# Attention ahead of two mixtures: one subtraction moved from VectorE to GpSimd, another moved ahead in VectorE's order

### Which function is being tuned?

```python
q_bits = (np.einsum('bhsd,dk->bhsk', q, proj) > 0)      # 6 bits, the same for k
mask = q_bucket[:, :, :, None] == k_bucket[:, :, None, :]
scores = np.where(mask, scale * np.matmul(q, k.transpose(0, 1, 3, 2)), -1e9)
attn = np.exp(scores - np.max(scores, axis=-1, keepdims=True))
attn = attn / (np.sum(attn, axis=-1, keepdims=True) + 1e-09)
x = np.matmul(attn, v)                                  # 1536 tokens x 512
# then for each token: relu(x @ w1[e]) @ w2[e] times its gate, e = argmax(x @ w_gate)
# then: xn = rmsnorm(x); (silu(xn @ w_gate) * (xn @ w_val)) @ w_out
```

### What does the change do?

The low part of q of pairs 2 to 7 is computed by GpSimd, in the even heads, between `value_low(h + 1)` and the low part of tile 4 of the probabilities, and no longer by VectorE at the end of the even heads. The low part of v transposed of pairs 3 to 7 stays on VectorE, in the same odd heads, but comes ahead of `value_sum_rows(h)` and not behind the signs. For pairs 0 to 2 that part stays where it was. The semaphores are the same.

```diff
                 if h == NH - 1:
                     first_split(2)
+                p = h // 2 + 2
+                if h == hash_slot(p) and 2 < p < PAIRS:
+                    vt_low(p)
                 value_sum_rows(h)
                 dve.wait_ge(exp_done, UNITS * h + 2 * DVE_TILE + 2)
                 V.tensor_tensor(probs_lo[h % 2][:, DVE_TILE, :], probs[h % 2][:, DVE_TILE, :],
                                 probs_up[h % 2][:, DVE_TILE, :], ALU.subtract).then_inc(plo_dve_ready, 1)
-                p = h // 2 + 2
                 if h == hash_slot(p) and p < PAIRS:
                     signs(p)
-                    vt_low(p)
-                if h and h % 2 == 0 and h // 2 + 1 < PAIRS:
-                    query_low(h // 2 + 1)
+                    if p == 2:
+                        vt_low(p)
...
+            def query_low(p):
+
+                pool.wait_ge(hashed, p + 1)
+                G.tensor_tensor(pair_up[p % 2][:, 0, :], pair_in[p % 2][:, 0, :], pair_up[p % 2][:, 0, :], ALU.subtract)\
+                    .then_inc(q_lo_ready, 1)
+
...
                 if h + 1 < NH:
                     value_low(h + 1)
+                if h and h % 2 == 0 and h // 2 + 1 < PAIRS:
+                    query_low(h // 2 + 1)
                 if h == NH - 2:
                     first_split(0)
                 for t in range(DVE_TILE + 1, T):
                     low_part(h, t)
```

### What does the profiler show before the change?

How to read it: one execution, slowest core, us unless ns; L and a number is a source line. 1 busy time by engine, 2 the same in 40 slices (tenths; PEclk the granted TensorE clock), 3 DMA queues, 4 the chain that set the end, 5 groups by cost and what they waited for, 6 DMA issues and landing times.

```text
span 627.8 us, 14274 instructions
## 1 busy us (share of the span) xinstructions
PE 559.3 (89%) x5880; PEld 455.7 (73%) x5892; DVE 411.2 (65%) x693; ACT 337.4 (54%) x569; POOL 385.6 (61%) x239
## 2 busy tenths in 40 slices
PE   1789999999999958699999999557999999999995
PEld 0257666666676658699999999545888888888884
DVE  6678888899888578344444446677888555555551
ACT  1156555565555543285666668647665655465542
POOL 5097697787877956989999798502222432234223
PEclk9999999999999987899999999976999999999999
DMA  5976768558647924997777779960000010001001
GB/s 151 252 182 157 166 152 199 121 145 218 127 96 190 403 79 157 189 303 294 268 267 270 252 287 273 358 244 0 1 1 1 25 43 1 0 2 67 1 1 67
DMA packets 59872, 94.34 MB, mean 150 GB/s; under 512 B 30432, under 2 KB 35104, under 8 KB 58784
## 3 DMA queue, kind: packets, MB, share of 16 engines
q1 hardware_dynamic: 57888, 87.12, 47.7%
q0 software_dynamic: 1920, 6.31, 2.6%
HBM read 76.98 MB, written 6.30 MB: 133 GB/s over the span
## 4 chain that ended last, share of the span: by engine, by line
PE 67%; DVE 16%; POOL 6%; issue 4%; DMA 3%; ACT 2%; SPq 1%; POOLq 0%; DVEq 0%; ACTq 0%
PE psum L899 11%; PE psum L891 10%; PE psum L926 5%; PE psum L927 5%; PE psum L626 4%; PE psum L842 3%; PE psum L844 3%; PE psum L843 3%; PE psum L820 3%; PE psum L822 3%; PE psum L821 3%; POOL low L1612 3%; DVE psum L1250 3%; PE psum L640 3%; PE psum L641 2%
## 5 line engine op out<-in xcount | busy, mean ns | idle before, releaser
L1590 POOL TENSOR_TENSOR probs_lo<-probs 128x768 bf16<-128x768 f32 x80 | 119.3, 1499 | 56.3 <-ACT probs L1010 55.9
L1674 POOL TENSOR_TENSOR s_rest<-gv,s_high 128x512 fp32r<-128x512 f32 x36 | 54.2, 1506 | 152.9 <-ACT s_high L1172 152.9
L1612 POOL TENSOR_TENSOR low<-ring 128x2048 bf16<-128x2048 f32 x39 | 139.0, 3601 | 8.6 <-DMA ring<-in_moe_w 8.6
L1010 ACT ACTIVATE probs<-psum 128x384 f32<-128x384 f32 x192 | 92.6, 489 | 73.6 <-PE psum L641 71.1
L1250 DVE TENSOR_REDUCE psum<-psum 128x1 f32<-128x768 f32 x96 | 88.6, 960 | 16.3 <-PE psum L626 15.5
L891 PE MATMUL psum<-cols_high,parts 128*128 128x512 f32 x288 | 77.9, 393 | 6.1 <-DVE parts L1481 3.8
L1038 ACT ACTIVATE hT<-psum 128x512 bf16<-128x512 f32 x80 | 47.4, 598 | 50.0 <-PE psum L822 50.0
L1445 DVE SCALAR_TENSOR_TENSOR hT<-psum,hT 128x512 bf16<-128x512 f32 x80 | 53.7, 689 | 29.7 <-ACT hT L1038 28.7
L842 PE MATMUL psum<-hT,ring 128*128 128x0 bf16 x320 | 67.7, 235 | 4.8 <-POOL low L1612 2.0
L891 PEld LDWEIGHTS psum<-cols_high,parts 128*128 128x128 f32 x288 | 54.5, 190 | 18.2 <-issue 6.9
L843 PE MATMUL psum<-hT,ring 128*128 128x0 bf16 x320 | 67.7, 235 | 0.0
(11 more groups left out here) (217 smaller groups left out, 1429.4 us busy)
## 6 DMA issues: line engine op xcount, KB each, us to landing
ring<-in_moe_w SPq DMA_DIRECT2D x20, 2048.0 KB, 8.6
pair_in<-in_qk SPq DMA_DIRECT2D x8, 1152.0 KB, 5.7
head<-in_qk SPq DMA_DIRECT2D x16, 384.0 KB
head<-in_qk SPq DMA_DIRECT2D x32, 192.0 KB, 6.1
head<-pair_in SPq DMA_DIRECT2D x32, 192.0 KB, 3.1
value<-in_v SPq DMA_DIRECT2D x16, 192.0 KB, 6.5
ring<-in_moe_w_gate SPq DMA_DIRECT2D x4, 768.0 KB, 10.6
ring<-in_moe_w_val SPq DMA_DIRECT2D x4, 768.0 KB, 11.7
```

Source lines behind the costliest of these rows:

```text
L1010: nc.scalar.activation(probs[h % 2][:, t, half * HALF:(half + 1) * HALF], bank(ST_BANK + n % 2)[:, 0:HALF], ACT.Exp, scale=SCALE).then_inc ...
L1590: G.tensor_tensor(probs_lo[par][:, t, :], probs[par][:, t, :], probs_up[par][:, t, :], ALU.subtract)\
L1612: G.tensor_tensor(half_of(lower, k, side), half_of(whole, k, side), half_of(high, k, side), ALU.subtract)\
```

### How long did it take before?

| | |
|---|---|
| median of 3 | 632.31 us (629.84 to 632.4) |
| the profiled execution's own time | 629.59 us |
| its span | 627.8 us |
| TensorE busy | 559.3 us (89%) |
| VectorE busy | 411.2 us (65%) |
| ScalarE busy | 337.4 us (54%) |
| GpSimd busy | 385.6 us (61%) |
| busy from 120 to 150 us (PE, DVE, ACT, POOL) | 28.59, 26.28, 16.69, 21.95 of 30 us |

### What happened to the run time?

Run time went down by 0.91%.

| | before | after |
|---|---|---|
| median | 631.36 us (4 runs, 629.84 to 632.4) | 625.8 us (4 runs, 623.78 to 627.54) |
| the profiled execution, and its span | 629.59 us, 627.8 us | 627.54 us, 625.7 us |
| TensorE busy | 559.3 us | 563.3 us (90%) |
| VectorE busy | 411.2 us | 395.2 us (63%) |
| GpSimd busy | 385.6 us | 400.1 us (64%) |

The ratio after to before is 0.9909, with a 95% interval of 0.9887 to 0.9931: 5.6 us faster by the medians. The forecast was 9 us, 623.3 us in a range from 618.5 to 628.5.

A forecast was written before the change was run, and what follows sets the result against it. The prediction saw a head-by-head loop of TensorE and VectorE, about 12.6 us each, as the bound. About 6 us for q plus 3 to 3.5 for v, less 0.5, gave 9 us from 632.3: 623.3 us, range 618.5 to 628.5.

The forecast's parts named there:

- the wait of about 1 us a head: TensorE's weight loads waiting for VectorE's reduction: 11.5 us in 12 waits; gone in six even heads, about 6 us.
- the second term: Low part of v transposed moved into VectorE's wait: next reduction 0.7 us earlier in five odd heads, 3 to 3.5 us.
- VectorE's idle time: VectorE's wait for the value sum, 0.67 us each without the longest, said to take in the moved 1.98 us.
- The wait that the prediction set against the gain: Value sum rows 1.3 us later in five odd heads, only just before the turning of the maxima; 0.5 us off.
- 1.45 us of idle time: GpSimd's idle 0.62 and 0.83 us before tiles five and six, against q's 1.47 us; last tile hardly later.

### Why the direction was right and the gain too large

A loop is the work on one head, odd or even by the head's number, measured between the moments at which ScalarE places the maxima of two heads. An odd loop shows what VectorE and GpSimd did at the end of the even loop ahead of it, and the other way round.

**The main cause of the measured gain** is that VectorE no longer computes the low part of q at the end of the even loops, ahead of the reductions that TensorE waits for. With this move alone the kernel took 626.61 us against 631.12 us before, a ratio of 0.9914 (0.9880 to 0.9948), while the whole change gives 0.9909 (0.9887 to 0.9931). Over the 13 loops that the change can touch it gained 5.8 us of the whole change's 6.2 us. The prediction had priced it at 6 us, by the wait of about 1 us a head that TensorE's weight loads had for the reductions, in six heads, all of which should go. The mechanism was right and so was the sum: the odd loops fell from 13.4 to 12.4 us. That the size came out so well is partly luck. The 1 us is a mean over two kinds of loop, 1.6 us in the odd ones and 0.3 us in five of the six even ones, and in the odd loops, the only ones that this move touches, the 1.6 us fell to 0.6 us and not to nothing.

**The step that failed** is the second term, 3 to 3.5 us less 0.5 us for the low part of v transposed, put ahead of the value sum rows. With this move alone the kernel took 631.11 us against 631.12 us, a ratio of 0.9983 (0.9954 to 1.0012), and the loops gained 0.6 us. In the whole change it adds 0.4 us to the move of q. It has two parts:

- In even loops it does bring something, 0.4 us each, from 12.0 to 11.6 us in five loops, so 2.0 us and not 3 to 3.5. The prediction took 0.7 us each from VectorE's idle time. But VectorE could come to its next reduction some 1.8 us earlier: 1.98 us and 0.2 us of idle time left the end of the loop, and only 1.0 us less 0.7 us of idle time came in ahead. It didn't help: in the changed kernel VectorE then waits 1.3 us for the value products ahead of its normalization. TensorE had little to gain: its weight loads waited only 0.3 us for the reduction in an even loop before, which the mean of 1 us a head had hidden. Without that wait TensorE is busy 11.64 of the 11.64 us of an even loop (11.79 of 12.03 before), and at 11.6 us even loops stand in four kernels with quite different loads on VectorE and GpSimd. That is TensorE's own work.
- In odd loops most of it is taken back: 12.4 us with the move of q alone, 12.7 us with both, 0.3 us in five loops and 0.2 us in a sixth, 1.6 us in all. The shorter even loop leaves GpSimd too little time for its five low tiles, the low parts of v, k and q and the rows of x. GpSimd is at work, or held up by VectorE, without a gap for 20.6 us (102.03 to 122.67), and TensorE's value products wait 0.6 us for the last low tile, in five loops. Neither the kernel before nor the one with the move of q alone has this wait there. With the low part of k moved from the even loops into GpSimd's idle time in the odd ones, the odd loops fell to 12.35 us with even loops still at 11.6 us, 1.8 us in all, and these waits shrank from 2.9 us to 0.2. The last low tile was then done 3.5 us after the maxima were placed, against 4.3 us in the changed kernel and 3.9 us with the move of q alone. So it was GpSimd's sum in the even loop that held the odd loops.

**The wait that the prediction set against the gain** was another: late value sum rows, 0.5 us in all. In the changed kernel TensorE does not wait for them. It waited 0.6 us for them in five loops when the low part of q was also computed by VectorE ahead of them; that kernel took 630.95 us, as much as before. It also shows that the engine mattered for q, since an early place on VectorE gains only 1.9 us in the loops.

**What the prediction overlooked** is that a subtraction of GpSimd and one of VectorE do not run side by side. It set down 1.47 us for the low part of q on GpSimd, the length of the same subtraction for k, and held that against 1.45 us of idle time. In the changed kernel that instruction took 2.19 us: it had to wait for VectorE's subtraction of tile 3, which in turn had waited for `value_lo` of GpSimd. With these 0.7 us more, and the loop 0.4 us shorter, GpSimd had too little time. The place of the one instruction did not matter: with the low part of q between tiles 4 and 5 it took 1.47 us, tile 4 took 1.94 us, the last low tile was again done 4.3 us after the maxima were placed, and the loops stayed at 12.7 and 11.6 us.

**The rest of the kernel** hides part of the gain in single executions. In the profiled one the last head's maxima are placed 4.6 us earlier (207.87 against 212.50 us), the end comes only 2.1 us earlier. (It is 4.6 and not 6.2 us since this execution placed the maxima of head 2 1.6 us later than that of the kernel before, ahead of anything that was changed.) TensorE's granted clock is part of it. Its two windows with the largest difference, before:

```profile
225.00:240.00 15.00, 6.19 (x111) 6.10 (x114) 13.30 (x46) 3.26 (x14) 6.77 (x6) 0.74 0.10 36
...
380.00:440.00 60.00, 42.81 (x583) 36.45 (x581) 39.56 (x60) 38.83 (x52) 23.45 (x9) 0.86 0.65 219
```

and after (length, busy time of PE, PEld, DVE, ACT, POOL, granted clock, DMA share, GB/s):

```profile
225.00:240.00 15.00, 8.00 (x66) 7.78 (x72) 13.65 (x57) 3.38 (x14) 6.75 (x7) 0.66 0.19 71
...
380.00:440.00 60.00, 43.51 (x533) 36.66 (x531) 38.13 (x58) 36.68 (x51) 20.50 (x8) 0.80 0.58 198
```

The clock falls from 2.4 GHz to 1.2 GHz for a part of these stretches, after TensorE has stood idle at the change of stages: in the kernel before it was busy 0.26 us from 230 to 234 us, and its granted clock was 0.50 from 234 to 238 us. The mean granted clock differs from one execution to the next: of 23 executions of the kernel before, the 11 with a mean granted clock under 0.967 took 633.6 us on average, the 12 others 630.1 us. That is a difference of 3.4 us that no change of the kernel made. Whether the change itself makes the low clock a little more frequent stays open: 3 of its 4 executions had 0.965, one had 0.973.

### What carries over to other kernels?

Take an instruction's length on one engine from the places where the other engine is quiet, and what lies above it as a wait: 1.98 and 2.33 us were about 1 us of work. Split a total of waits by the kind of loop before you price a move by its mean: 11.5 us in 12 waits were 1.6 us in one kind and 0.3 us in the other, and the move that touched only the second kind gained 0.4 us a loop. When work is moved to an engine that has idle time, add up that engine's work over the shortened loop and not over the old one; the second of two moves can use up the room that the first one needs. And before work is put later on a producer, look at what stands behind its consumer in an in-order queue: one late low part held up hash bits that had nothing to do with it, and cost 12 us.

### What did the runs show of the hardware?

- Subtractions with two SBUF inputs on VectorE and on GpSimd shut each other out: whoever comes second ends 0.8 to 0.9 us (VectorE) or 1.3 us (GpSimd, 0.7 us for the shorter `value_lo`) after the end of the other's instruction, nearly its whole length alone. VectorE's takes 0.95 to 1.05 us alone and up to 2.33 us; GpSimd's takes 1.47 us alone and 2.19 us; `value_lo` takes 0.91 us alone and 1.70 us. Where GpSimd's subtraction for q takes 1.47 us, VectorE's beside it takes 2.28 us; where GpSimd's takes 2.19 us, VectorE's takes 1.24 us, 0.28 us more than alone, since it came 0.42 us ahead of the end of `value_lo`. The Trainium skill, "SBUF — State Buffer", section "Who interferes with whom", says that a VectorE instruction with two SBUF inputs contends with a GpSimd instruction that reads SBUF, and the traces agree.
- VectorE's reductions from PSUM do not take part in this: their mean is 0.96 us in all eight kernels, from 62 to 200 us, whatever GpSimd does. The Trainium skill, "SBUF — State Buffer", section "Who interferes with whom", has it that a reduction on this chip never contends, and the traces agree.
- Between two instructions of GpSimd that follow each other without a gap a waiting subtraction of VectorE gets in: in the changed kernel it took its turn between `value_lo` and the low part of q, and the latter started to work only after it.
